# Multiplying 10 of the 25 loads of q and k as three products of rounded halves

### Which function is being tuned?

```python
def attention(q, k, v, tau):                     # q, k, v: (1, 6016, 256)
    qn = q / (norm(q, axis=1, keepdims=True) + 1e-6)
    kn = k / (norm(k, axis=1, keepdims=True) + 1e-6)
    s = kn.transpose(0, 2, 1) @ qn / tau         # (256, 256): channels by channels
    a = softmax(s, -1)
    return v @ a
def ffn1(x):                                     # w_in (256, 2048), w_out (2048, 256)
    h = x @ w_in
    p = a[0] + a[1]*h + a[2]*h**2 + a[3]*h**3
    return (p / (1 + abs(b[0])*abs(h) + abs(b[1])*h**2 + 1e-6)) @ w_out
def ffn2(x):
    h = x @ w_in2
    return (h * clip(h + 3, 0, 6) / 6) @ w_out2
out = ffn2(ffn1(attention(q, k, v, tau)))        # float32
```

### What does the change do?

Loads 4, 6, ..., 22 are no longer multiplied in fp32. Each is rounded into a high half (by ScalarE for 4, 8, 12, 16, 20, behind its square; by VectorE for 6, 10, 14, 18, 22, behind its sum), GpSimd subtracts to get the low half, and TensorE multiplies high by high, high by low and low by high. The halves have four buffers. TensorE waits for the low half of such a load instead of for the load itself. The other 15 loads stay as they were.

```diff
--- before.py
+++ after.py
@@ -70,6 +70,12 @@
     loads = [(i, 1) for i in range(SINGLE)] + [(i, min(QK, TILES - i)) for i in range(SINGLE, TILES, QK)]
     NQK = 8
 
+
+
+    SPLIT_LOADS = [4, 6, 8, 10, 12, 14, 16, 18, 20, 22]
+    SPLIT_BUFFERS = 4
+    assert all(loads[n][1] == QK for n in SPLIT_LOADS)
+
     NORMS_BEHIND, SPREAD_BEHIND = len(loads) - 3, len(loads) - 2
     LOWEST = -3.0e38
     EPS_NORM, EPS_SUM, Q_CONST = 1e-6, 1e-9, 1.0 + 1e-6
@@ -105,6 +111,10 @@
 
 
         sb("up_to_2_kb", [P, 224], fp32)
+
+        halves = ExitStack()
+        qk_hi, qk_lo = (sb(f"qk_{x}", [P, SPLIT_BUFFERS, 2, QK, C], f32r, halves) for x in ("hi", "lo"))
+        halves.close()
         wf_hi, wf_lo = (sb(f"wf_{x}", [P, CT, F], f32r) for x in ("hi", "lo"))
         wd1_hi, wd2_hi = (sb(f"{x}_hi", [P, J, C], f32r) for x in ("wd1", "wd2"))
         wu2_hi = sb("wu2_hi", [P, CT, F], f32r)
@@ -180,6 +190,7 @@
         consts_in, qk_squared, qk_summed, qk_multiplied, qk_half_made = map(
             sem, ("consts_in", "qk_squared", "qk_summed", "qk_multiplied", "qk_half_made"))
         qk_in = [sem(f"qk_in_{i}") for i in range(NQK)]
+        qk_hi_by_act, qk_hi_by_dve, qk_lo_done = map(sem, ("qk_hi_by_act", "qk_hi_by_dve", "qk_lo_done"))
         w1_in = [sem(f"w1_in_{i}") for i in range(2)]
         v0_in, v1_half_in, v_in, vT_psum, consts_spread = map(
             sem, ("v0_in", "v1_half_in", "v_in", "vT_psum", "consts_spread"))
@@ -445,6 +456,10 @@
                 nc.gpsimd.tensor_tensor(g2_lo[:, j % 4, 0:w], R[:, j % 2, 0:w], g2_hi[:, j % 4, 0:w].bitcast(fp32),
                                         ALU.subtract).then_inc(g2_lo_done, 1)
 
+
+            for s, n in enumerate(SPLIT_LOADS):
+                pool.wait_ge(qk_hi_by_dve if s % 2 else qk_hi_by_act, s // 2 + 1)
+                low_half(qk_lo[:, s % SPLIT_BUFFERS], qk[:, n % NQK], qk_hi[:, s % SPLIT_BUFFERS]).then_inc(qk_lo_done, 1)
 
             pool.wait_ge(square_rows_summed, 1)
             for part in range(4):
@@ -518,11 +533,21 @@
                                         start=(n == 0 and i == 0),
                                         stop=(n == len(loads) - 1 and i == loads[n][1] - 1))
 
+            def qk_split_product(s, i, c):
+
+                hi, lo = (x[:, s % SPLIT_BUFFERS] for x in (qk_hi, qk_lo))
+                cols = slice(c * P, (c + 1) * P)
+                return split_product(OP[:, c, 0:C], hi[:, 1, i, cols], lo[:, 1, i, cols], hi[:, 0, i, :], lo[:, 0, i, :],
+                                     False, False)
+
             for n, (_, m) in enumerate(loads[:-1]):
-                pe.wait_ge(qk_in[n % NQK], 32 * (n // NQK + 1))
+                if n in SPLIT_LOADS:
+                    pe.wait_ge(qk_lo_done, SPLIT_LOADS.index(n) + 1)
+                else:
+                    pe.wait_ge(qk_in[n % NQK], 32 * (n // NQK + 1))
                 for i in range(m):
                     for c in range(CT):
-                        done = qk_product(n, i, c)
+                        done = qk_split_product(SPLIT_LOADS.index(n), i, c) if n in SPLIT_LOADS else qk_product(n, i, c)
                 done.then_inc(qk_multiplied, 1)
                 if n == COEF_SPREAD:
                     pe.wait_ge(consts_in, 48)
@@ -756,6 +781,11 @@
                     act.wait_ge(qk_summed, n - 1)
                 nc.scalar.activation(squares[:, n % 2, :, 0:m, :], qk[:, n % NQK, :, 0:m, :], ACT.Square)\
                    .then_inc(qk_squared, 1)
+                if n in SPLIT_LOADS[0::2]:
+                    s = SPLIT_LOADS.index(n)
+                    if s >= SPLIT_BUFFERS:
+                        act.wait_ge(qk_multiplied, SPLIT_LOADS[s - SPLIT_BUFFERS] + 1)
+                    nc.scalar.activation(qk_hi[:, s % SPLIT_BUFFERS], qk[:, n % NQK], ACT.Copy).then_inc(qk_hi_by_act, 1)
                 if n == 2:
                     act.dma_start(coef_row[:, 0:4], a.rearrange("(o n) -> o n", o=1)).then_inc(consts_in, 16)
                     act.dma_start(coef_row[:, 4:6], b.rearrange("(o n) -> o n", o=1)).then_inc(consts_in, 16)
@@ -943,6 +973,11 @@
                     dve.wait_ge(qk_summed, n)
                 nc.vector.tensor_tensor(square_sum[:, :, 0:m, :], square_sum[:, :, 0:m, :],
                                         squares[:, n % 2, :, 0:m, :], ALU.add).then_inc(qk_summed, 1)
+                if n in SPLIT_LOADS[1::2]:
+                    s = SPLIT_LOADS.index(n)
+                    if s >= SPLIT_BUFFERS:
+                        dve.wait_ge(qk_multiplied, SPLIT_LOADS[s - SPLIT_BUFFERS] + 1)
+                    nc.vector.tensor_copy(qk_hi[:, s % SPLIT_BUFFERS], qk[:, n % NQK]).then_inc(qk_hi_by_dve, 1)
                 if n == COEF_USED + 1:
                     exact_root()
                 if n == V0_SPLIT:
```

### What does the profiler show before the change?

The page is one execution under the profiler, slowest core; times in us unless marked ns, Lnnn a source line. Parts: engine busy times, 40 slices in busy tenths (PEclk is TensorE's granted clock), DMA queues, the critical chain, the costliest instruction groups (busy, mean ns, idle before and its releaser), DMA issues.

```text
span 1104.4 us, 15702 instructions
## 1 busy us (share of the span) xinstructions
PE 1094.1 (99%) x4966; PEld 913.9 (83%) x4966; DVE 901.2 (82%) x1288; ACT 818.3 (74%) x1461; POOL 781.7 (71%) x624
## 2 busy tenths in 40 slices
PE   9999999999999999999999999999999999999998
PEld 8877688888888888888888888888888888888888
DVE  6799988888888888888788788788888888877742
ACT  6789887777777777777777777777777777776644
POOL 0478899777777777677777777777767777766653
PEclk9999999999999999999999999999999999999999
DMA  9960010020011011011011011001001001001010
GB/s 349 295 166 1 1 20 1 0 33 7 1 20 20 1 20 20 1 19 19 0 19 19 1 20 20 1 8 32 1 1 24 11 1 20 0 2 20 1 20 15
DMA packets 105472, 33.92 MB, mean 31 GB/s; under 512 B 92982, under 2 KB 98742, under 8 KB 105398
## 3 DMA queue, kind: packets, MB, share of 16 engines
q1 hardware_dynamic: 104960, 32.65, 12.0%
q10 hardware_dynamic: 438, 0.39, 0.1%
HBM read 26.87 MB, written 6.16 MB: 30 GB/s over the span
## 4 chain that ended last, share of the span: by engine, by line
PE 92%; DVE 3%; POOL 2%; issue 1%; ACT 1%; DMA 0%; SPq 0%; DVEq 0%; ACTq 0%
PE H L486 15%; PE H L488 15%; PE H L487 15%; PE OP L487 7%; PE OP L488 7%; PE OP L486 7%; PE YP L486 7%; PE YP L488 7%; PE YP L487 7%; PE OP L517 3%; POOL g_lo L437 1%; DVE H L1034 1%; POOL SQ L425 1%; DVE T L1027 1%; DVE g_hi L1042 1%
## 5 line engine op out<-in xcount | busy, mean ns | idle before, releaser
L431 POOL TENSOR_TENSOR SQ<-SQ,AB 128x512 f32<-128x512 f32 (+1 forms) x174 | 226.8, 1304 | 238.0 <-ACT SQ L824 238.0
L445 POOL TENSOR_TENSOR g_lo<-R,g_hi 128x512 fp32r<-128x512 f32 (+1 forms) x191 | 243.2, 1273 | 23.0 <-ACT g_hi L856 23.0
L437 POOL TENSOR_TENSOR g_lo<-SQ,Y 128x512 fp32r<-128x512 f32 (+1 forms) x192 | 247.4, 1289 | 12.5 <-DVE SQ L1077 12.3
L822 ACT ACTIVATE AB<-H 128x512 f32<-128x512 f32 (+1 forms) x174 | 102.3, 588 | 141.1 <-PE H L488 140.8
L1042 DVE SCALAR_TENSOR_TENSOR g_hi<-H,coef,Y 128x512 fp32r<-128x512 f32 (+1 forms) x192 | 141.7, 738 | 69.7 <-ACT Y L843 68.3
L849 ACT ACTIVATE R<-H 128x512 f32<-128x512 f32 (+1 forms) x192 | 113.4, 590 | 84.7 <-PE H L488 84.0
L1027 DVE TENSOR_TENSOR T<-T,H 128x512 f32<-128x512 f32 (+1 forms) x192 | 128.9, 671 | 44.7 <-ACT T L830 44.7
L1083 DVE SCALAR_TENSOR_TENSOR R<-R,H 128x512 f32<-128x512 f32 (+1 forms) x192 | 128.7, 670 | 43.2 <-ACT R L849 33.5
L486 PE MATMUL H<-vT_hi,wf_hi 128*128 128x512 f32 (+1 forms) x384 | 149.4, 389 | 3.4 <-DVE wf_lo L993 1.8
L486 PE MATMUL YP<-g_hi,wd_hi 128*128 128x512 f32 (+1 forms) x384 | 149.3, 389 | 1.5 <-POOL g_lo L437 1.4
L1034 DVE SCALAR_TENSOR_TENSOR H<-T,coef,H 128x512 f32<-128x512 f32 (+1 forms) x192 | 143.0, 745 | 6.8
(11 more groups left out here) (124 smaller groups left out, 2050.4 us busy)
## 6 DMA issues: line engine op xcount, KB each, us to landing
qk<-in_q SPq DMA_DIRECT2D x22, 256.0 KB, 5.6
qk<-in_k SPq DMA_DIRECT2D x22, 256.0 KB, 6.5
out<-o_tok SPq DMA_DIRECT2D x88, 64.0 KB, 1.9
v_blocks<-in_v SPq DMA_DIRECT2D x80, 64.0 KB, 2.3
wd_raw<-in_moe_w_out SPq DMA_DIRECT2D x8, 512.0 KB, 9.4
wu_raw<-in_moe_w_in SPq DMA_DIRECT2D x4, 512.0 KB, 9.1
w_raw_a<-in_moe_w_in SPq DMA_DIRECT2D x2, 1024.0 KB, 7.5
v_blocks<-in_v SPq DMA_DIRECT2D x1, 512.0 KB, 7.0
```

What stands on the lines that cost most here:

```text
L431: nc.gpsimd.tensor_tensor(SQ[:, j % 4, 0:w], SQ[:, j % 4, 0:w], AB[:, j % 2, 0:w], ALU.add)\
L437: nc.gpsimd.tensor_tensor(g1_lo[:, j % 4, 0:w], SQ[:, j % 4, 0:w], Y[:, j % 2, 0:w], ALU.mult)\
L445: nc.gpsimd.tensor_tensor(g2_lo[:, j % 4, 0:w], R[:, j % 2, 0:w], g2_hi[:, j % 4, 0:w].bitcast(fp32), ALU.subtract).then_inc(g2_lo_done, 1)
```

### How fast was the old version?

| | |
|---|---|
| median of 3 runs | 1106.54 us (1106.47 to 1106.94) |
| the profiled execution | 1106.2 us, span 1104.4 us |
| TensorE matmul busy | 1094.1 us (99%) |
| VectorE busy | 901.2 us (82%) |
| ScalarE busy | 818.3 us (74%) |
| GpSimd busy | 781.7 us (71%) |
| granted TensorE clock, mean | 1.0 of full speed |
| last product of q and k starts | 48.4 us from the span's start |

### What was predicted before the run?

The norms need the last sum of q and k's squares; late halves and added VectorE copies were to start them about 5.5 us later, little won back: 1106.5 + 5.5 = 1112.0 us, range 1108.0 to 1115.5.

### Did it help?

The kernel now needs 1.6% more time.

With the change the kernel takes 1123.97 us (median; 1123.89 to 1124.46) against 1106.65 us before (four executions of each): 17.3 us more, a ratio of 1.0155 with a 95% interval of 1.014 to 1.017. The range on record ended at 1115.5 us. The direction was right, the size was not.

The account below looks back on a forecast made before the run.

Parts of the forecast that it names:

- VectorE runs its sums back to back from there, 1.23 us each: From the delayed square 15 on, VectorE sums without gaps at 1.23 us each, plus three more copies, 2 to 3.5 us.
- GpSimd's idleness: During the q and k loads GpSimd idles; its subtraction was put at 2.35 us per split load a round.
- latency for TensorE: TensorE takes loads in order; square, round and subtraction bring load 4 near 13.6 us instead of 9.5, next even ones late too.
- nothing won back behind them: Norms, softmax, first block and GpSimd's weight subtractions start about 5.5 us later, so little is won back.
- ScalarE's three weight rounds: They come between the last squares and the root at 44.75 us, so they follow the late squares.
- The 5.5 us of the forecast: Norms, softmax and the first block were to start about 5.5 us later, added to 1106.5 us.
- the v block's rounding: First v block's transposes, behind load 10, slip some 4 us; ScalarE, rounding them at 25.82, waits about 3 us before square 15.
- The last square: ScalarE's squares were to end 5 to 6 us later than 40.7 us.
- VectorE's casts: Rounding a split load on VectorE was estimated at 0.6 to 1.2 us a round.
- TensorE's saving: In the q and k products, three records take 0.40 us, or perhaps 0.35, against 0.40: 40 products save 0 to about 3 us.

### Why was the prediction wrong in its size?

**The main cause.** The ten subtractions on GpSimd and VectorE's sums of squares exclude each other: a sum that meets a subtraction takes 2.4 to 3.2 us instead of 1.23, and nine of the 22 did. The 22 sums grew from 26.9 to 42.6 us, and since they set when the norms can start, the kernel went from 1106.65 to 1123.97 us. Ten such subtractions alone, of unused scratch, put into the kernel before, cost 18.9 us (1125.67). With the running sum moved to PSUM, so that VectorE reads only one operand from SBUF, the changed kernel took 1111.88 us, and that move alone, in the kernel before, changed nothing that could be measured (ratio 1.0003, 0.9993 to 1.0012). So 12.1 of the 17.3 us come back when the turn-taking goes. The two shares don't add up the other way round: the other 5.1 us are delays that run beside the late sums and show only when these are gone. The Trainium skill, "SBUF — State Buffer", section "SBUF: two separate sides", says that VectorE and GpSimd share one pair of SBUF ports as an exclusive lock, held for the whole instruction, and that a VectorE operation with two SBUF inputs contends for it with a GpSimd operation that reads SBUF. The traces agree: the waiting sum ends 1.10 us after the subtraction, the waiting subtraction 2.20 us after the sum.

**The step that failed.** "VectorE runs its sums back to back from there, 1.23 us each." Beside the subtractions the sums took 1.94 us in the mean. The 1.23 us was a duration taken from a stretch in which GpSimd was idle, used for a stretch in which the change keeps GpSimd busy. The forecast named GpSimd's idleness as room and priced the subtraction only as latency for TensorE. The question to ask of the engine that is already full is what it shares with the engine that the change wakes up.

**What was right.** Late sums, a late root, late norms and softmax, with nothing won back behind them: the root of the norms, which opens the softmax, was 18.2 us late and the span 18.3 us longer. TensorE got load 4 at 14.26 us, 13.6 forecast. One link of the path was not as forecast. It had ScalarE's three weight rounds between the last square and the root; in the changed kernel these were done at 60.02 us, before the last sum (61.1 us), and the root then waited 2.91 us for TensorE's products of the summed squares. The weight rounds set the root's start only in the changed kernel with the sum in PSUM. The 5.5 us of the forecast are close to the 5.1 us that are left when the turn-taking is taken out.

**Right in sum, less so in its terms.** In the changed kernel with the running sum in PSUM, so without the turn-taking, the v block's rounding came at 27.56 us instead of 25.82, 1.7 us late where about 4 were forecast, with a wait of 0.67 us where about 3 were. The last square was 4.3 us late (5 to 6 forecast), and 2.7 us of waiting (0.6 before) came from what the forecast didn't have: the weight transfers stand in the queue behind the loads, and these wait for buffers that TensorE releases late. That the two come near the forecast together is luck. VectorE's casts took 0.69 us, the low end of the 0.6 to 1.2 allowed.

**TensorE's saving.** Zero to 3 us was forecast, though 0.40 against 0.35 us a product over 40 products, the forecast's own terms, make 2 us. In the changed kernel at full clock the 12 records of a split load come 0.12 us apart, 1.4 us for the load, against 1.73 us for eight fp32 records before; ten loads would save 3 us at most. But loads 4, 10 and 18, multiplied after waits of 2.6 to 4.3 us, ran at 1.2 GHz with 0.213 us between records, 2.6 us for a load. In the changed kernel the saving was never on the path: with all loads multiplied in fp32 again, and rounds and subtractions kept, the last sum ended 0.6 us earlier, not later.

### What carries over to other kernels?

An idle GpSimd is not free room beside a full VectorE: look first at whether VectorE's instructions there read two operands from SBUF, and price each meeting as the two durations added, not overlapped. The meeting costs most where VectorE sets the pace: here the sums decided when the norms could start. In a profile the loss doesn't appear as a wait; it shows as the same instruction, same shape, grown in mean length on both engines. Where such a pair must run together, keeping one of VectorE's operands in PSUM parted them here at no cost that could be measured (1107.09 against 1106.75 us). And what delays the buffers of one ring delays every transfer queued behind it: here the first weight transfer was issued 4.6 us late.

### What did the runs show of the hardware that was not expected?

- VectorE and GpSimd alternate whole instructions: a subtraction ends 2.20 us after the sum before it, a sum 1.10 us after the subtraction before it, while both records (3.2 and 3.3 us) are stretched and count as busy. Alone they take 1.23 and 2.35 us. A 128x1 operation that takes 0.22 us stood 1.96 us behind a subtraction.
- The exclusion goes by where the operands lie, not by size: the same add with its running sum in PSUM took 1231 ns beside subtractions of 2384 ns. Where it writes is not what counts: a VectorE subtraction that reads PSUM and SBUF and writes SBUF kept its length beside GpSimd (1.28 us for two, 1.28 before).
- Rounded 128x256 matmuls came 0.12 us apart at full clock and 0.213 us apart at the 1.2 GHz level, granted after TensorE had waited 2.6 to 4.3 us.
- With TensorE idle for 16.4 and 16.9 us in front of the norms, the eight fp32 records of q and k behind that wait took 3.7 us together instead of 2.0: an idle engine cost the chain about 1.9 us when its turn came.
